# Third place for the memory's output, second places for factors and x, and weight loads moved to the end of a pass

### What does this kernel compute?

```python
scores = scale * q @ k.T                       # causal mask, then softmax
local = softmax(scores) @ v
q_p = where(q > 0, q, exp(q) - 1) + 1
mem_out = (q_p @ M_prev) / (q_p @ z_prev + 1e-6)
x = g * mem_out + (1 - g) * local              # g = sigmoid(beta), per head
x = g1(x @ w_in) @ w_out                       # g1(h): h if h >= 1, 0 if h <= -1, else (h + 1)**2 / 4
out = g2(x @ w2_in) @ w2_out                   # g2(h): max(0.01 * h, h)
```

### Which lines change?

For passes under 8 (`PLAIN`) the memory's output has three places and not two, and the factors `bc` and the sum `xt` have two and not one. The additional places lie in the buffer `PTl`, which those passes do not use otherwise. The waits are loosened to match: the copy of the memory's output waits for the scaling of pass n - 3 and not n - 2, and the factors and x wait for the last reader of pass n - 2 and not n - 1. Separately, the loads of the first layer's weights move. Before, each of the opening passes 0 to 4 issued its own unit's load near its beginning, and slots 5, 6 and 7 issued theirs at step 1. After, pass 0 loads unit 0 at its beginning, passes 0, 1 and 2 issue the next pass's unit behind the factors, and units 4 to 7 are loaded in the slots and steps of `LOAD_WEIGHTS_AT`.

```diff
--- before.py
+++ after.py
@@ -105,6 +105,8 @@
 
 WEIGHTS_AT = {(5, 5): 8, (5, 7): 9, (6, 5): 10, (6, 7): 11, (7, 5): 12, (7, 7): 13, (8, 1): 14, (8, 5): 15}
 
+LOAD_WEIGHTS_AT = {(5, 1): 4, (5, 7): 5, (6, 7): 6, (7, 5): 7}
+
 SECOND = [0, 1, 2, 3, 4, 5, 6, 8, 7]
 
 
@@ -168,7 +170,7 @@
         vraw, Vs = low("Vs", [P, 5, 2, 2, D])
         prob = sb("prob", [P, 2, 2, P_COLS])
         PT, PTh = low("PTh", [P, 2, PT_COLS])
-        PTl = sb("PTl", [P, 2, PT_COLS], F32R)
+        spare, PTl = low("PTl", [P, 2, PT_COLS])
         mem = sb("mem", [P, 2, 2, QL[0]])
         bc = sb("bc", [P, 2, QL[0]])
         xt = sb("xt", [P, QL[0]])
@@ -234,9 +236,25 @@
         def k_place(n):
             return kraw_odd if odd(n) else kraw
 
+
+
+        spares = spare[:, :, :].rearrange("p h c -> p (h c)")
+        mem_third = spares[:, 0:2 * QL[0]].rearrange("p (h c) -> p h c", h=2)
+        bc_odd = spares[:, 2 * QL[0]:4 * QL[0]].rearrange("p (s c) -> p s c", s=2)
+        xt_odd = spares[:, 5 * QL[0]:6 * QL[0]]
+
+        def mem_place(n):
+            return (mem[:, 0, :, :], mem[:, 1, :, :], mem_third)[n % 3] if n < PLAIN else mem[:, n % 2, :, :]
+
+        def bc_place(n):
+            return bc_odd if odd(n) else bc[:, :, :]
+
+        def x_rows(n):
+            return xt_odd if odd(n) else xt[:, :]
+
         def x_place(n):
 
-            return slice(TAIL * part(n), QL[0])
+            return x_rows(n)[:, TAIL * part(n):QL[0]]
 
         def reload_unit(m, lag):
 
@@ -272,8 +290,8 @@
                 w = QL[part(n)] // D
                 sp.wait_ge(mem_out, n + 1)
                 after(sp, rn_sum, n)
-                sp.dma_start(rn[0:D, 6:6 + w], mem[D:D + 1, n % 2, 0, 0:w * D].rearrange("o (p i) -> o p i", p=D)).then_inc(n_cut, 16)
-                sp.dma_start(rn[0:D, 11:11 + w], mem[0:1, n % 2, 1, 0:w * D].rearrange("o (p i) -> o p i", p=D)).then_inc(n_cut, 16)
+                sp.dma_start(rn[0:D, 6:6 + w], mem_place(n)[D:D + 1, 0, 0:w * D].rearrange("o (p i) -> o p i", p=D)).then_inc(n_cut, 16)
+                sp.dma_start(rn[0:D, 11:11 + w], mem_place(n)[0:1, 1, 0:w * D].rearrange("o (p i) -> o p i", p=D)).then_inc(n_cut, 16)
 
             def send_norms(n):
                 w = QL[part(n)] // D
@@ -291,9 +309,10 @@
 
             def spread_factors(n):
                 sp.wait_ge(rn_sent, sent_before(n + 1))
-                after(sp, x_done, n)
+                after(sp, bc_in, 32 * n)
+                after(sp, x_done, n - 1 if n <= PLAIN else n)
                 for h in range(2):
-                    sp.dma_start(bc[D * h:D * h + D, :, 0:QL[part(n)]],
+                    sp.dma_start(bc_place(n)[D * h:D * h + D, :, 0:QL[part(n)]],
                                  rn_dram[n, h, :, 0:QL[part(n)]].partition_broadcast(D)).then_inc(bc_in, 16)
 
             def store_tail(n):
@@ -301,7 +320,7 @@
                 after(sp, tail_stored, 16 * n)
                 i, j = n % PAIRS // 4, n % 4
                 to = left_dram[pair(n)] if part(n) == 0 else last_dram[j, :, TAIL * i:TAIL * i + TAIL]
-                sp.dma_start(to, xt[:, C:C + TAIL]).then_inc(tail_stored, 16)
+                sp.dma_start(to, x_rows(n)[:, C:C + TAIL]).then_inc(tail_stored, 16)
 
             def load_tail(n):
                 sp.wait_ge(tail_stored, 16 * n)
@@ -332,7 +351,8 @@
             def opening(n):
                 front, back, last = stage(n)
                 load_qk(front + 1)
-                load_weights(0, n)
+                if n == 0:
+                    load_weights(0, 0)
                 if back is not None:
                     send_sums(back)
                 cut_norms(front)
@@ -341,6 +361,8 @@
                     store_tail(last)
                 if back is not None:
                     spread_factors(back)
+                if n < OPENING - 2:
+                    load_weights(0, n + 1)
                 load_v(front)
                 send_norms(front)
 
@@ -388,8 +410,8 @@
             for g in range(8 * OPENING, G_END):
                 n, k, m = g // 8, g % 8, g - G0
                 slot(n, k)
-                if n < UNITS and k == 1:
-                    load_weights(0, n)
+                if (n, k) in LOAD_WEIGHTS_AT:
+                    load_weights(0, LOAD_WEIGHTS_AT[n, k])
                 u = reload_unit(m, 4)
                 if u is not None:
                     load_weights(1, u)
@@ -583,13 +605,13 @@
                 after(sc, x_lo, b)
                 for h in range(2):
                     sc.wait_ge(pv_done, values_before(b) + h + 1)
-                    sc.activation(xt[D * h:D * h + D, x_place(b)], At[D - D * h:2 * D - D * h, 2 + h, 0:ql], ACT.Copy).then_inc(x_part, 1)
+                    sc.activation(x_place(b)[D * h:D * h + D, :], At[D - D * h:2 * D - D * h, 2 + h, 0:ql], ACT.Copy).then_inc(x_part, 1)
 
             def memory_out(n):
                 ql = QL[part(n)]
                 sc.wait_ge(mem_done, n + 1)
-                after(sc, mem_scaled, 2 * (n - 1))
-                sc.activation(mem[:, n % 2, :, 0:ql], At[:, 0:2, 0:ql], ACT.Copy).then_inc(mem_out, 1)
+                after(sc, mem_scaled, 2 * (n - 2 if n < PLAIN else n - 1))
+                sc.activation(mem_place(n)[:, :, 0:ql], At[:, 0:2, 0:ql], ACT.Copy).then_inc(mem_out, 1)
 
             def plain_weights(b):
                 sc.wait_ge(t_done, turned_before(b) + 1)
@@ -709,7 +731,7 @@
                 if part(n) == 1:
                     sc.wait_ge(tail_in, 16 * (n - PAIRS + 1))
                 after(sc, h_done, 2 * UNITS * (c - 1))
-                sc.activation(Xh[:, c % 2, j, :], xt[:, 0:C], ACT.Copy).then_inc(x_hi, 1)
+                sc.activation(Xh[:, c % 2, j, :], x_rows(n)[:, 0:C], ACT.Copy).then_inc(x_hi, 1)
 
             def split_chunk(c):
                 sc.wait_ge(chunk_in, 16 * (c - CHUNKS + 2))
@@ -787,9 +809,9 @@
 
             def plain_sum(b):
                 ve.wait_ge(pv_done, values_before(b) + 1)
-                after(ve, tail_stored, 16 * b)
-                after(ve, x_lo, b)
-                ve.tensor_copy(xt[:, x_place(b)], At[:, 2, 0:QL[part(b)]]).then_inc(x_sum, 1)
+                after(ve, tail_stored, 16 * (b - 1))
+                after(ve, x_lo, b - 1)
+                ve.tensor_copy(x_place(b), At[:, 2, 0:QL[part(b)]]).then_inc(x_sum, 1)
 
             def weights_low(b, h):
                 for i, (_, src, cols, dst) in enumerate(GROUPS[part(b)]):
@@ -801,7 +823,7 @@
             def values_sum(b):
                 ql = QL[part(b)]
                 for h in range(2):
-                    x = xt[D * h:D * h + D, x_place(b)]
+                    x = x_place(b)[D * h:D * h + D, :]
                     ve.wait_ge(x_part, 2 * split_before(b) + h + 1)
                     ve.tensor_tensor(x, At[D * h:D * h + D, 2 + h, 0:ql], x, ALU.add).then_inc(x_sum, 1)
 
@@ -904,7 +926,7 @@
             def split_slot(n):
                 c, j = n // 4, n % 4
                 ve.wait_ge(x_hi, n + 1)
-                ve.tensor_tensor(Xl[:, c % 2, j, :], xt[:, 0:C], Xh[:, c % 2, j, :].bitcast(F32), ALU.subtract).then_inc(x_lo, 1)
+                ve.tensor_tensor(Xl[:, c % 2, j, :], x_rows(n)[:, 0:C], Xh[:, c % 2, j, :].bitcast(F32), ALU.subtract).then_inc(x_lo, 1)
 
             def split_chunk(c):
                 for i in range(2):
@@ -990,15 +1012,15 @@
                 gp.wait_ge(mem_out, n + 1)
                 for h in range(2):
                     r = slice(D * h, D * h + D)
-                    gp.tensor_tensor(bc[r, 1, 0:ql], mem[r, n % 2, h, 0:ql], bc[r, 1, 0:ql], ALU.mult).then_inc(mem_scaled, 1)
+                    gp.tensor_tensor(bc_place(n)[r, 1, 0:ql], mem_place(n)[r, h, 0:ql], bc_place(n)[r, 1, 0:ql], ALU.mult).then_inc(mem_scaled, 1)
                     gp.wait_ge(mem_scaled, 2 * n + h + 1)
 
             def finish(n):
-                ql, x = QL[part(n)], xt[:, x_place(n)]
+                ql, x = QL[part(n)], x_place(n)
                 gp.wait_ge(x_sum, values_before(n + 1))
-                gp.tensor_tensor(x, x, bc[:, 0, 0:ql], ALU.mult).then_inc(x_scaled, 1)
+                gp.tensor_tensor(x, x, bc_place(n)[:, 0, 0:ql], ALU.mult).then_inc(x_scaled, 1)
                 gp.wait_ge(x_scaled, n + 1)
-                gp.tensor_tensor(x, x, bc[:, 1, 0:ql], ALU.add).then_inc(x_done, 1)
+                gp.tensor_tensor(x, x, bc_place(n)[:, 1, 0:ql], ALU.add).then_inc(x_done, 1)
 
             def slot(n, k):
                 front, back, last = stage(n)
```

### What does the profiler show before the change?

How to read it: one execution, slowest core, us unless ns; L and a number is a source line. 1 busy time by engine, 2 the same in 40 slices (tenths; PEclk the granted TensorE clock), 3 DMA queues, 4 the chain that set the end, 5 groups by cost and what they waited for, 6 DMA issues and landing times.

```text
span 1069.2 us, 19830 instructions
## 1 busy us (share of the span) xinstructions
PE 1038.1 (97%) x7776; PEld 965.1 (90%) x7776; DVE 405.8 (38%) x1081; ACT 534.2 (50%) x1176; POOL 433.4 (41%) x405
## 2 busy tenths in 40 slices
PE   6779999999999999999999999999999999999998
PEld 4569999999999999999999999999999999999997
DVE  5555656555555554555531136211211111111111
ACT  5657667776767767677743356222222222222221
POOL 1535746466455454644542248322222222222221
PEclk9789999999999999999999999999999999999999
DMA  5644222222322332322211055010100101001000
GB/s 159 187 109 144 58 71 59 60 77 67 83 68 64 77 73 58 80 64 65 66 37 42 1 195 181 20 40 1 40 20 21 40 2 40 20 21 40 1 21 21
DMA packets 88607, 66.54 MB, mean 62 GB/s; under 512 B 53825, under 2 KB 78017, under 8 KB 88513
## 3 DMA queue, kind: packets, MB, share of 16 engines
q1 hardware_dynamic: 88512, 65.26, 22.5%
HBM read 54.53 MB, written 10.63 MB: 61 GB/s over the span
## 4 chain that ended last, share of the span: by engine, by line
PE 88%; issue 5%; POOL 2%; DVE 2%; ACT 1%; DMA 1%; SPq 1%; POOLq 0%; ACTq 0%; DVEq 0%
PE Hp L529 13%; PE Hp L530 13%; PE Hp L531 13%; PE Yp L546 6%; PE Yp L552 6%; PE Yp L553 6%; PE Yp L554 6%; PE Yp L547 6%; PE Yp L548 6%; PE At L490 4%; PE At L465 4%; PE At L414 4%; PE At L450 1%; POOL bc L993 1%; DMA rn_scratch<-rt 1%
## 5 line engine op out<-in xcount | busy, mean ns | idle before, releaser
L1048 POOL TENSOR_TENSOR Gl<-Gl_raw,Gh 128x512 fp32r<-128x512 f32 x144 | 194.3, 1349 | 429.1 <-ACT Gh L734 428.9
L529 PE MATMUL Hp<-Xh,WAh 128*128 128x256 f32 x1152 | 331.8, 288 | 9.1 <-DVE Xl L907 9.1
L530 PE MATMUL Hp<-Xl,WAh 128*128 128x256 f32 x1152 | 326.8, 284 | 0.0
L531 PE MATMUL Hp<-Xh,WAl 128*128 128x256 f32 x1152 | 326.6, 284 | 0.0
L529 PEld LDWEIGHTS Hp<-Xh,WAh 128*128 128x128 f32 x1152 | 221.2, 192 | 17.2 <-DVE Xl L907 10.9
L530 PEld LDWEIGHTS Hp<-Xl,WAh 128*128 128x128 f32 x1152 | 221.6, 192 | 2.7
L531 PEld LDWEIGHTS Hp<-Xh,WAl 128*128 128x128 f32 x1152 | 221.5, 192 | 0.0
L546 PE MATMUL Yp<-Gh,WBh 128*128 128x256 f32 x576 | 170.0, 295 | 0.5 <-POOL Gl L1048 0.5
L919 DVE TENSOR_TENSOR Gl_raw<-Hp,Gl_raw 128x512 f32<-128x512 f32 x72 | 49.8, 691 | 314.6 <-ACT Gl_raw L726 314.6
L726 ACT ACTIVATE Gl_raw<-Hp 128x512 f32<-128x512 f32 x72 | 43.1, 598 | 243.7 <-PE Hp L531 243.7
L547 PE MATMUL Yp<-Gl,WBh 128*128 128x256 f32 x576 | 162.6, 282 | 0.0
(11 more groups left out here) (114 smaller groups left out, 1611.4 us busy)
## 6 DMA issues: line engine op xcount, KB each, us to landing
WAl_raw<-w_in SPq DMA_DIRECT2D x16, 512.0 KB, 5.4
WBl_raw<-w_out SPq DMA_DIRECT2D x16, 512.0 KB, 5.8
bc<-rn_scratch SPq DMA_DIRECT2D x32, 160.0 KB, 3.1
Vs_raw<-vv SPq DMA_DIRECT2D x16, 320.0 KB, 3.5
yT_scratch<-xraw SPq DMA_DIRECT2D x9, 512.0 KB, 3.9
kraw<-kk SPq DMA_DIRECT2D x16, 288.0 KB, 4.0
xraw<-yT_scratch SPq DMA_DIRECT2D x9, 512.0 KB, 3.8
bc<-rn_scratch SPq DMA_DIRECT2D x32, 128.0 KB, 3.0
```

What stands on the lines that cost most here:

```text
L529: pe.matmul(h, WAh[:, f, j, :], Xh[:, c % 2, j, :], start=(j == 0), stop=False)
L530: pe.matmul(h, WAh[:, f, j, :], Xl[:, c % 2, j, :], start=False, stop=False)
L531: last = pe.matmul(h, WAl[:, f, j, :], Xh[:, c % 2, j, :], start=False, stop=(j == DT - 1))
L1048: gp.tensor_tensor(Gl[:, U % 2, :], act[:, U % 2, :], Gh[:, U % 2, :].bitcast(F32), ALU.subtract).then_inc(g_lo, 1)
```

### What were the times without the change?

| | |
|---|---|
| time, median of 3 runs | 1068.77 us (1066.92 to 1069.22) |
| profiled execution, its own time | 1070.99 us |
| its span | 1069.2 us |
| PE (TensorE) busy | 1038.1 us, 97% |
| PEld (TensorE weight load) busy | 965.1 us, 90% |
| ACT (ScalarE) busy | 534.2 us, 50% |
| POOL (GpSimd) busy | 433.4 us, 41% |
| DVE (VectorE) busy | 405.8 us, 38% |
| DMA queue q1, share of 16 engines | 22.5% |

### What did the forecast say?

The prediction took a loop through ScalarE's wait for GpSimd's scaling to pace the opening, TensorE to limit later. About 5 us from three passes plus 1 to 2 us made about 6.5 us: 1062.3 us, range 1056.5 to 1067.5.

### What happened to the run time?

Run time stayed within half a per cent, down by 0.49%.

The changed kernel takes 1063.21 us (median of 5 runs, 1062.48 to 1063.36), the kernel before 1068.31 us beside it (1066.92 to 1069.22). The ratio is 0.9951, with a 95% interval of 0.9936 to 0.9966: 5.1 us faster. In a later series it was 0.9941 (0.9928 to 0.9953), 1062.23 against 1068.73 us. The ratios given here are not formed from the two medians and can differ from theirs a little.

The account below looks back on a forecast made before the run.

Parts of the forecast that it names:

- That only the opening matters: Whole kernel: the gain lies ahead of the first hidden matmul; TensorE, the limit from about 80 us, keeps the lead.
- Three passes give about 5 us: Opening passes: a third place for the memory's output removes ScalarE's wait for GpSimd's scaling, about 5 us over three passes.
- Its length of a pass: Opening passes: about 10.7 us per pass now, not much under 8.6 us possible, 9.0 us taken after the change.
- The other term: First passes: the factors' small transfers no longer stand behind 1 MB of weights, 1 to 2 us, estimated without a row.
- The late units: Pass 5: weight unit 4, loaded shortly before its split, could make ScalarE and everything behind it wait; no size given.
- The delayed values and q: Opening passes: weights at a pass's end delay values and next q and k by 3 us a pass; about 1072 us.

Follow-up runs that it names:

- light loads: Kernel before with weight loads of units 1 to 4 cut to an eighth, GpSimd filling the rest with zeros: 1069.13 us against 1068.54, ratio 1.0008.

### Why was the prediction right in its time and wrong in its cause?

**Time and range.** 1062.3 us was predicted, 1056.5 to 1067.5 us; 1063.21 us was measured against 1068.31 us for the kernel before, a gain of 5.1 us where 6.5 us were forecast.

**That only the opening matters held.** The prediction said that TensorE is the limit later and keeps the lead that it is given. From the first hidden matmul to the end the span is 1005.0 us before and 1004.7 us after; that matmul starts at 55.97 us and not 64.23.

**The main cause is the order of the transfers, not the places.** Before, each opening pass issued 1 MB of weights and behind it the row sums and memory norms, 1 to 3 KB that the next factors wait for. With the weights behind the factors and nothing else changed, the kernel took 1062.79 us against 1068.73 (ratio 0.9952, 0.9939 to 0.9964), which is 5.9 us by the medians and 5.1 us by the ratio. The whole change beside it took 1062.23 us (0.9941, 0.9928 to 0.9953), so the order gives all of the gain but 0.6 us. In the profile the norms' transfers of 1.2 KB landed in 1.9 us and not 3.4, and the first factors were issued at 18.00 us and not 21.41.

**The step that failed: "Three passes give about 5 us", by the third place.** With all the places and the old order the kernel took 1069.68 us against 1070.31 (0.9997, 0.9988 to 1.0005). The wait that the prediction read, 9.6 us of ScalarE for GpSimd's scaling of the pass two before, was real and did vanish. But it hid another: the factors can be issued only when the row sums have landed, and those stood in the queue behind the weights. Issued at 28.66 us in the kernel before and at 26.20 us with the places alone, both times behind weights of 25 us, they let the factors go out at 32.84 and at 32.89 us. SyncE's waits for the sums grew from 5.4 to 10.6 us, and the norms' transfers from 3.4 to 4.7 and 5.3 us. The prediction looked for the next limit in GpSimd and in the length of the factor loop and took the transfers at the duration they had; those durations contained the weights.

Its length of a pass was near nevertheless: it took 10.7 us, read from one pass, as the present length and 9.0 us as the new one. In the profiles three passes have 11.3 us on average before and 9.4 us after the whole change, the shortest 8.3 us, under the 8.6 us that it took as the floor. But 1.5 to 3.3 us of the 5.5 come with the moved loads alone.

**The other term was mis-sized.** The prediction gave the moved loads 1 to 2 us, in the first passes alone, without a row. With the loads moved the first factors did come 3.4 us earlier in the profile; the three passes behind them shrank by 1.5 and 3.3 us more in two profiles, and the medians give 4.8 and 5.9 us in all (1065.49 against 1070.31 us with all the moves of the loads, 1062.79 against 1068.73 us with the order alone). The two errors, 5 for about 0.6 and 1.5 for about 5, cancelled; that the time came out is luck.

**The late units did no harm.** The prediction feared that unit 4, loaded in slot 5, would hold ScalarE up. With the loads of unit 4 and of the units behind it deferred, and nothing else changed, the kernel took 1068.64 us against 1068.73: no loss, and no gain from having 1 MB less in the opening.

**The delayed values and q were real, but small.** The prediction's way to 1072 us was a delay of 3 us a pass. The values' load did take up to 7.12 us behind the weights, and TensorE waited 3.7 us for it in one pass. Loading them ahead of the weights gave 1064.80 us against 1070.31 (0.9943), the same as the change (0.9941 and 0.9951): TensorE's wait for the norms' reciprocals rose from 6.9 to 9.0 us and ScalarE's for VectorE's first step on q from 6.1 to 8.8.

**What the places are worth.** With the weight loads cut to an eighth, adding the places took the kernel from 1069.13 to 1066.79 us, 2.3 us (0.9972 to 0.999 of the kernel before, against 0.9999 to 1.0017). Added to the right order, they gave 0.6 us (1062.79 to 1062.23), inside the intervals. Whether that is a gain at all stays open, and so does why less of them is left than behind light loads.

### What carries over to other kernels?

Before giving a stage more buffers, look at what the released instruction will be issued behind: a wait that disappears on an engine can come back in full as time in the DMA queue, as the 2.5 us did here. Place large transfers that nobody needs soon behind the small ones that the next pass waits for; here that was worth 5.9 us by itself, the wrong place (ahead of the factors) cost 6.7 us, and the buffers alone gave nothing that shows. When a change has two parts, a right total says nothing of either; run each alone.

### What did the runs show that was not expected?

**A run of fills on GpSimd held up a VectorE instruction.** In the run with light loads GpSimd filled weight buffers with zeros at the start. Its timeline:

```profile
2.33 0.85 POOL L1063 MEMSET WAl_raw<- 128x896 f32 x1
3.08 5.79 DVE L829 TENSOR_SCALAR phi<-qraw 128x320 f32<-128x320 f32 x1 [2.12 <-DMA qraw<-qq]
3.11 0.85 POOL L1064 MEMSET WBl_raw<- 128x896 f32 x1
...
7.84 0.85 POOL L1064 MEMSET WBl_raw<- 128x896 f32 x1
```

and that of the kernel before:

```profile
3.02 0.33 DVE L825 TENSOR_SCALAR phi<-qraw 128x320 f32<-128x320 f32 x1 [2.06 <-DMA qraw<-qq]
```

The same instruction takes 5.79 and not 0.33 us; it ends 0.2 us after the last of eight fills of 0.85 us (8.87 against 8.69 us). The work of an engine that seemed idle delayed everything behind it: the first copy of the memory's output starts at 12.86 and not at 7.78 us. At the first factors 1.7 us of that are left (23.13 against 21.41 us), since the light loads gain there, and the experiment's sum can't be taken as it is. The Trainium skill describes such a lock between VectorE and GpSimd in "SBUF — State Buffer", section "Who interferes with whom": the two share a pair of ports, whoever issues first has it for its whole instruction, and an instruction of the other that needs the pair is blocked fully. The trace agrees on the full block; but it lasted through eight instructions of GpSimd, 5.46 us, and not through one.

**Weights on another queue, issued at about the same moment, went with as long a landing as weights ahead in the same queue.** With the weights on ScalarE's queue the 160 KB of factors on SyncE's took 4.8 us, as when they stood behind the weights in one queue (4.8 us), and 3.3 us in the kernel before.
